# Linear attention and two MLPs on one core: product banks of PSUM shared by all units, five instead of three banks for results

**Profiler page.** How to read it: one execution, slowest core, us unless ns; L and a number is a source line. 1 busy time by engine, 2 the same in 40 slices (tenths; PEclk the granted TensorE clock), 3 DMA queues, 4 the chain that set the end, 5 groups by cost and what they waited for, 6 DMA issues and landing times.

```text
span 999.0 us, 15621 instructions
## 1 busy us (share of the span) xinstructions
PE 984.9 (99%) x5728; PEld 940.3 (94%) x5728; DVE 584.6 (59%) x937; ACT 415.7 (42%) x674; POOL 545.0 (55%) x557
## 2 busy tenths in 40 slices
PE   7999999999999999999999999999999999999998
PEld 6899999989999999999999999999899999999997
DVE  5688777965454454544545456555655555555555
ACT  4877777876455333253333633333321113021110
POOL 4833333599998831645317998999921342531111
PEclk9999999999999999999999999999999999999999
DMA  7222223316779754554542735875985565665531
GB/s 205 75 76 74 81 79 118 118 57 237 257 253 357 293 191 171 204 192 171 190 171 104 271 132 232 302 280 233 357 302 208 200 223 218 222 238 216 190 117 63
DMA packets 45216, 191.77 MB, mean 192 GB/s; under 512 B 22240, under 2 KB 24288, under 8 KB 32096
## 3 DMA queue, kind: packets, MB, share of 16 engines
q1 hardware_dynamic: 45008, 190.72, 53.6%
q10 hardware_dynamic: 144, 0.20, 0.1%
HBM read 134.81 MB, written 56.10 MB: 191 GB/s over the span
## 4 chain that ended last, share of the span: by engine, by line
PE 93%; DVE 2%; POOL 1%; ACT 1%; issue 1%; SPq 1%; DMA 0%; DVEq 0%
PE y_ps L727 20%; PE ab_ps L704 16%; PE y_ps L731 15%; PE d_ps L704 12%; PE b_ps L704 9%; PE a_ps L704 6%; PE num_ps L627 5%; PE proj_ps L578 4%; PE kv_ps L597 4%; PE q_tr_ps L609 1%; POOL x_ops L368 1%; DVE den L1016 1%; PE kv_ps L591 1%; DMA a_raw<-w_in 0%; SPq L451 0%
## 5 line engine op out<-in xcount | busy, mean ns | idle before, releaser
L345 POOL TENSOR_TENSOR g_split<-hid,g_split 128x384 fp32r<-128x384 f32 x168 | 166.4, 1019 | 315.4 <-ACT g_split L945 315.4
L1116 DVE TENSOR_TENSOR x<-y_ps,x 128x384 f32<-128x384 f32 (+1 forms) x258 | 155.4, 604 | 127.1 <-PE y_ps L727 81.0
L727 PE MATMUL y_ps<-g_split,dn_w 128*128 128x384 f32 x1152 | 203.3, 334 | 0.4 <-DVE x L1113 0.4
L727 PEld LDWEIGHTS y_ps<-g_split,dn_w 128*128 128x128 f32 x1152 | 200.0, 188 | 0.7 <-DVE x L1113 0.7
L704 PE MATMUL ab_ps<-x_ops,up_w 128*128 128x384 f32 x900 | 171.2, 335 | 0.0
L704 PEld LDWEIGHTS ab_ps<-x_ops,up_w 128*128 128x128 f32 x900 | 157.9, 188 | 1.3
L731 PE MATMUL y_ps<-dn_w,g_split 128*128 128x512 f32 x648 | 150.0, 390 | 0.0
L731 PEld LDWEIGHTS y_ps<-dn_w,g_split 128*128 128x128 f32 x648 | 121.3, 188 | 24.9 <-issue 0.2
L704 PE MATMUL d_ps<-x_ops,up_w 128*128 128x384 f32 x720 | 144.1, 334 | 0.0
L704 PEld LDWEIGHTS d_ps<-x_ops,up_w 128*128 128x128 f32 x720 | 126.5, 188 | 0.0
L704 PE MATMUL b_ps<-x_ops,up_w 128*128 128x384 f32 x540 | 108.0, 334 | 0.0
(11 more groups left out here) (68 smaller groups left out, 1213.4 us busy)
## 6 DMA issues: line engine op xcount, KB each, us to landing
up_w<-up_kept SPq DMA_DIRECT2D x40, 1792.0 KB, 7.4
up_kept<-up_w SPq DMA_DIRECT2D x20, 1792.0 KB, 9.2
dn_w<-dn_kept SPq DMA_DIRECT2D x28, 1024.0 KB, 4.8
dn_kept<-dn_w SPq DMA_DIRECT2D x14, 1024.0 KB, 6.7
d_raw<-w_out SPq DMA_DIRECT2D x14, 512.0 KB, 4.7
q_in<-q_t SPq DMA_DIRECT2D x8, 576.0 KB, 3.9
out<-x SPq DMA_DIRECT2D x18, 256.0 KB, 6.2
v_one<-v_n SPq DMA_DIRECT2D x32, 128.0 KB, 3.5
```

The source lines that it names most:

```text
L345: nc.gpsimd.tensor_tensor(g_split[:, q % 2, 1, at, :], hid[:, u % 3, at, :], g_split[:, q % 2, 0, at, :].bitcast(F32), ALU.subtract).then_ ...
L727: mm = nc.tensor.matmul(y_ps[:, o % 3, 0:HALF], dn_w[:, q % 2, wp, c, r % KC * P:(r % KC + 1) * P], g, start=c == 0 and m == 0, stop=c == ...
L1116: nc.vector.tensor_tensor(to, of, to, ALU.add).then_inc(y_summed, 1)
```

**Old kernel.**

| what | value |
|---|---|
| time, median of 3 runs (lowest to highest) | 1000.4 us (1000.21 to 1001.41) |
| time of the profiled execution | 1000.82 us |
| its span, first to last instruction | 999.0 us |
| TensorE matmul busy | 984.9 us, 99% |
| TensorE weight load busy (overlaps the matmuls) | 940.3 us, 94% |
| VectorE busy | 584.6 us, 59% |
| GpSimd busy | 545.0 us, 55% |
| ScalarE busy | 415.7 us, 42% |
| granted TensorE clock, of full speed | 1.000 |
| share of TensorE in the chain that ended last | 93% |

**Computes.**

```python
def attention(q, k, v, w_phi):
    def phi(x):
        proj = np.einsum('bhsd,df->bhsf', x, w_phi)
        proj = proj - np.max(np.abs(proj), axis=-1, keepdims=True)
        return np.concatenate([np.exp(proj), np.exp(-proj)], axis=-1)
    q_p, k_p = phi(q), phi(k)
    kv = np.einsum('bhsf,bhsd->bhfd', k_p, v)
    z = np.sum(k_p, axis=2)
    num = np.einsum('bhsf,bhfd->bhsd', q_p, kv)
    den = np.einsum('bhsf,bhf->bhs', q_p, z)[..., None] + 1e-06
    return num / den

def moe(x, w_in, w_out):                  # 2304 tokens
    r = np.maximum(x @ w_in, 0.0)
    return (r * r) @ w_out

def moe2(x, w_gate, w_val, w_out):
    gate = 1.0 / (1.0 + np.exp(-(x @ w_gate)))
    return (gate * (x @ w_val)) @ w_out
```

**Modification.** Before, banks a and b existed twice and a unit took one by its parity; bank d was one; results of `down` had three banks in turn. After, there is one bank a and one bank b for all units, and the two banks so freed go to the results, which have five in turn. So product 1 of a unit waits until the last unit (before: the one before the last) has had its product 4 read, and product 2 waits for the last unit's fifth `combine`; the result `o` waits for the sum of result `o - 5` instead of `o - 3`. The banks also lie elsewhere over those of the attention, and a wait of unit 1 for the attention's last-but-one copy of numerators is dropped.

```diff
@@ -54,6 +54,7 @@
     YN = 2 * KC
     ON = TB // P
     OPS = 7
+    YB = 5
     assert 2 * D == P and DF == P and TILES == 9 and KC == 4 and DM == 512 and NB * TB == TOKENS
 
     up_kept = nc.dram_tensor("up_kept", [PREP_UP, P, 2 * OPS * 256], F32, kind="Internal").ap()
@@ -114,14 +115,11 @@
         hid = ctx.enter_context(nc.sbuf_tensor("hid", [P, 3, 4, HALF], F32))
         up_w = (up_w0, up_w1, up_w2)
 
-        ab0_ps = ctx.enter_context(nc.psum_tensor("ab0_ps", [P, 2, 512], F32))
-        b1_ps = ctx.enter_context(nc.psum_tensor("b1_ps", [P, 512], F32))
-        y_ps = ctx.enter_context(nc.psum_tensor("y_ps", [P, 3, 512], F32))
         d_ps = ctx.enter_context(nc.psum_tensor("d_ps", [P, 512], F32))
-        a1_ps = ctx.enter_context(nc.psum_tensor("a1_ps", [P, 512], F32))
-        bank_a = (ab0_ps[:, 0, 0:HALF], a1_ps[:, 0:HALF])
-        bank_b = (ab0_ps[:, 1, 0:HALF], b1_ps[:, 0:HALF])
-        bank_d = (d_ps[:, 0:HALF], d_ps[:, 0:HALF])
+        y_ps = ctx.enter_context(nc.psum_tensor("y_ps", [P, YB, 512], F32))
+        b_ps = ctx.enter_context(nc.psum_tensor("b_ps", [P, 512], F32))
+        a_ps = ctx.enter_context(nc.psum_tensor("a_ps", [P, 512], F32))
+        bank_a, bank_b, bank_d = a_ps[:, 0:HALF], b_ps[:, 0:HALF], d_ps[:, 0:HALF]
 
         HALVES = (slice(1, 3), slice(0, 4, 3))
 
@@ -684,24 +682,22 @@
                         pe.wait_ge(up_lo, 2 * n + 1 + i)
                     if u == units_of(q)[0] and p == 0:
                         pe.wait_ge(x_lo, OPS * blk + i + 1)
-                    if i == 0 and u >= 2:
-                        if u - 2 >= U2 and (u - U2) % 2 == 1:
-                            pe.wait_ge(a_used, (u - 2 - U2) // 2 + 1)
+                    if i == 0 and u >= 1:
+                        if u - 1 >= U2 and (u - 1 - U2) % 2 == 1:
+                            pe.wait_ge(a_used, (u - 1 - U2) // 2 + 1)
                         else:
-                            pe.wait_ge(a_copied, u - 1 if u - 2 < U2 else U2 + (u - 2 - U2) // 2 + 1)
-                    if i == 1 and u >= 2:
-                        pe.wait_ge(sum_set, 5 * (u - 2) + 5)
+                            pe.wait_ge(a_copied, u if u - 1 < U2 else U2 + (u - 1 - U2) // 2 + 1)
+                    if i == 1 and u >= 1:
+                        pe.wait_ge(sum_set, 5 * (u - 1) + 5)
                     if i == 2 and u >= 1:
                         pe.wait_ge(sum_set, 5 * u - 1)
-                    if i == 1 and u == 1:
-                        pe.wait_ge(num_copied, HEADS * UNITS - 1)
                     if i == 3:
                         pe.wait_ge(s1_copied, u + 1)
                     if i >= 4:
                         pe.wait_ge(sum_set, 5 * u + i - 3)
                     for k in range(2):
                         for m, (wp, xp) in enumerate(TERMS):
-                            mm = nc.tensor.matmul(bank[u % 2], up_w[u % 3][:, wp, a, k * P:(k + 1) * P],
+                            mm = nc.tensor.matmul(bank, up_w[u % 3][:, wp, a, k * P:(k + 1) * P],
                                                   x_ops[:, i, xp, k, :], start=i < 3 and k == 0 and m == 0,
                                                   stop=k == 1 and m == 2, skip_group_check=True)
                     mm.then_inc(prod_done, 1)
@@ -718,17 +714,17 @@
                     o, r = y_before(q) + n, result(q, n)
                     if r == 0:
                         pe.wait_ge(g_lo, 4 * q + 4)
-                    if o >= 3:
-                        pe.wait_ge(y_summed, o - 2)
+                    if o >= YB:
+                        pe.wait_ge(y_summed, o - YB + 1)
                     for c in range(2):
                         for m, (wp, gp) in enumerate(TERMS):
                             if q < Q2:
                                 g = g_split[:, q % 2, gp, TILE_OF[c, r // KC], :]
-                                mm = nc.tensor.matmul(y_ps[:, o % 3, 0:HALF], dn_w[:, q % 2, wp, c, r % KC * P:(r % KC + 1) * P],
+                                mm = nc.tensor.matmul(y_ps[:, o % YB, 0:HALF], dn_w[:, q % 2, wp, c, r % KC * P:(r % KC + 1) * P],
                                                       g, start=c == 0 and m == 0, stop=c == 1 and m == 2)
                             else:
                                 g = g_split[:, q % 2, wp, TILE_OF[c, r // 3], r % 3 * P:(r % 3 + 1) * P]
-                                mm = nc.tensor.matmul(y_ps[:, o % 3, :], g, dn_w[:, q % 2, gp, c, :],
+                                mm = nc.tensor.matmul(y_ps[:, o % YB, :], g, dn_w[:, q % 2, gp, c, :],
                                                       start=c == 0 and m == 0, stop=c == 1 and m == 2)
                     mm.then_inc(y_done, 1)
 
@@ -922,7 +918,7 @@
 
             def relu_first(u):
                 act.wait_ge(prod_done, OPS * u + 4)
-                nc.scalar.activation(hid[:, u % 3, 0, :], bank_a[u % 2], ACT.Relu).then_inc(a_copied, 1)
+                nc.scalar.activation(hid[:, u % 3, 0, :], bank_a, ACT.Relu).then_inc(a_copied, 1)
 
             def square(u, j):
                 at = HALVES[j]
@@ -950,7 +946,7 @@
 
             def sigmoid_first(u):
                 act.wait_ge(prod_done, OPS * u + 4)
-                nc.scalar.activation(hid[:, u % 3, 0, :], bank_a[u % 2], ACT.Sigmoid).then_inc(a_copied, 1)
+                nc.scalar.activation(hid[:, u % 3, 0, :], bank_a, ACT.Sigmoid).then_inc(a_copied, 1)
 
             for kind, n, q in steps():
                 blk, p, pairs = block_of(q)
@@ -1086,12 +1082,12 @@
                 elif v >= 0:
                     dve.wait_ge(g_lo, 4 * (v if v < U2 else Q2 + (v - U2) // 2) + 4)
                 dve.wait_ge(prod_done, OPS * u + 1)
-                nc.vector.tensor_copy(hid[:, u % 3, 3, :], bank_a[u % 2]).then_inc(s1_copied, 1)
+                nc.vector.tensor_copy(hid[:, u % 3, 3, :], bank_a).then_inc(s1_copied, 1)
 
             def combine(u, i):
 
                 h = hid[:, u % 3]
-                bank = (bank_b, bank_d, bank_b, bank_d, bank_b)[i][u % 2]
+                bank = (bank_b, bank_d, bank_b, bank_d, bank_b)[i]
                 dve.wait_ge(prod_done, OPS * u + (2, 3, 5, 6, 7)[i])
                 if i == 0:
                     dve.wait_ge(s1_copied, u + 1)
@@ -1105,9 +1101,9 @@
                 t = blk % NB
                 o, r = y_before(q) + n, result(q, n)
                 if q < Q2:
-                    to, of = x[:, r % KC, t * TB + r // KC * HALF:t * TB + (r // KC + 1) * HALF], y_ps[:, o % 3, 0:HALF]
+                    to, of = x[:, r % KC, t * TB + r // KC * HALF:t * TB + (r // KC + 1) * HALF], y_ps[:, o % YB, 0:HALF]
                 else:
-                    to, of = out_tile(t, r), y_ps[:, o % 3, :].rearrange("p (j c) -> p j c", c=256)
+                    to, of = out_tile(t, r), y_ps[:, o % YB, :].rearrange("p (j c) -> p j c", c=256)
                 dve.wait_ge(y_done, o + 1)
                 if p == 0:
                     nc.vector.tensor_copy(to, of).then_inc(y_summed, 1)
@@ -1128,7 +1124,7 @@
                 k = (u - U2) // 2
                 dve.wait_ge(prod_done, OPS * u + 4)
                 dve.wait_ge(a_copied, U2 + k + 1)
-                nc.vector.tensor_tensor(hid[:, u % 3, 0, :], bank_a[u % 2], hid[:, (u - 1) % 3, 0, :],
+                nc.vector.tensor_tensor(hid[:, u % 3, 0, :], bank_a, hid[:, (u - 1) % 3, 0, :],
                                         ALU.mult).then_inc(a_used, 1)
 
             for kind, n, q in steps():
```

**Predicted.** The prediction took TensorE to bound the kernel in both MLPs. A gain of 0.4 us and a loss of 0.5 us summed to +0.1 us, giving 1000.5 us, range 999.6 to 1001.8, with 83% for the same time.

**Effect.** Change in run time: +0.3%.

The changed kernel took 1002.71 us (median of 18 runs, 1001.67 to 1007.22) against 1000.36 us (18 runs of the kernel before beside it); the ratio is 1.003, with a 95% interval of 1.0021 to 1.0039. Six of the 18 runs took 1004.5 to 1007.2 us and raise the median; the other twelve lie between 1001.67 and 1002.84 us, with a median of 1002.09 us. The kernel before has one such run, 1006.94 us; the median of its other 17 is 1000.33 us. Without the long runs the difference is thus 1.76 us, not 2.35. The profiled execution took 1002.16 us, its span is 1000.4 us, 1.4 us longer than before.

The account below looks back on a forecast made before the run.

Parts of the forecast that it names:

- Bank a is read early enough in all cases: Shared bank a, product 1 of each unit: no wait for the last unit's product 4 to be read, so no loss.
- Bank b late by 0.05 to 0.25 us, three times: Value's unit to next gate's, second MLP: product 2 waits for the fifth combine once per block, 0.2 to 0.8 us lost.
- The strongest way to a slower kernel: Gate to value and first MLP: 0.28 us to spare isn't enough, some 0.2 us lost each, 1004.6 us; slower 12%.
- The first `down` gains 0.4 us: First `down` of the first MLP: five result banks remove TensorE's one wait for the sum of a result, 0.4 us.

**Why the prediction was wrong.**

I had forecast no change (1000.5 us): 0.4 us gained at the first `down`, 0.5 us lost on bank b, nothing lost on bank a. The changed kernel took 1002.71 us against 1000.36, 0.3% slower.

The cause is two waits of TensorE for the shared banks. In the trace of the changed kernel they cost 1.03 us (bank a, once) and 0.50 + 0.33 + 0.38 us (bank b, once in each block of the second MLP), while the result banks give back 0.71 us: +1.60 us with the small steps. With the shared banks kept, but both waits shortened by a new order of instructions on ScalarE and VectorE, the kernel took 1000.13 us against 1000.23 before; so the banks' new places cost nothing measurable. The new order was not run on the kernel before, but behind the attention TensorE's only listed wait there was 0.4 us for the sum of a result, which that order does not touch.

- **Bank a is read early enough in all cases: this step failed.** The prediction put this term at nothing, without a row; it measured 1.03 us, and 1.27 in a second trace. The sigmoid that empties bank a stands in ScalarE's queue behind casts of weights that wait for GpSimd's sums, so in the third pair of the second MLP it started at 630.05 us, when TensorE was due at 629.75 with the product that now has to wait for it. Moving the last of these casts behind the sigmoid cut the loss in that stretch from 1.03 to 0.25 us (to 0.54 where VectorE's order was changed too). The trace of the kernel before showed it: there the sigmoid started at 631.07, and product 1 of the next unit at 630.23, ahead of it. With bank a twice again the stretch added 0.01 us instead of 1.03, and the kernel took 1000.85 us.
- **Bank b late by 0.05 to 0.25 us, three times: right place, wrong size.** The mechanism was the one forecast, the multiplication by the gate ahead of the fifth combine, for which product 2 of the next unit waits. The three stretches added 0.33 to 0.50 us. I took the start of product 2 from the chain of waits (600.31 + 1.04 = 601.35) and the end of the combine from the timeline (601.40). In the timeline the same twelve matmuls start at 600.15, which puts product 2 at 601.19, and the combine 0.21 us behind it, not 0.05. In the changed kernel the weight load began another 0.12 us after the combine's end; product 2 was 0.35 us late and product 3 0.45. With bank b twice again the three stretches added nothing (0.03 to -0.07 us), and the kernel took 1001.06 us.
- **The strongest way to a slower kernel, a loss at all 18 passages from gate to value and three of the first MLP: not so.** Apart from the one place where the sigmoid was late, the differences there are 0.03 us or less from `down` to `down`. The 0.28 us between the last combine and product 2 were enough.
- **The first `down` gains 0.4 us: right, but it gained 0.71.** The wait list counts idle time from the end of the matmul ahead. Start to start, the first `down` took 9.03 us before (224.97 to 234.00, the next product) and 8.32 after (224.71 to 233.03). With three result banks in turn and shared product banks the gain was gone and the kernel took 1003.08 us. The Trainium skill ("Perfetto Trace Analysis", Tensor Engine Instruction) says that the end of a TensorE instruction is estimated by the profiler and not observed. The trace agrees in this: matmul groups shown as 1.20 us long start 1.04 us apart.
- **The range, 999.6 to 1001.8 us, was too narrow** for a sum in which one term had no row under it. With the measured sizes the sum would have been 1000.4 + 1.6 = 1002.0 us. The waits explain +1.60 us in one trace and +1.77 in a second, and a second set of runs differs by +1.46 us (1001.69 against 1000.23). The first set differs by 1.76 us when the runs above 1003 us are left out on both sides; the other 0.6 us of its +2.35 come from these long runs. Eight of 30 runs of the changed kernel were above 1003 us, and five of 73 of the kernel before. In three variants of the kernel such runs came from a multiplication by the gate of up to 8.14 us, a wait of TensorE for results behind it, and a lower clock after the wait. Whether the change makes them more frequent, by moving the multiplication against GpSimd's work, stays open.

**What to carry to other kernels.**

A second bank does not only hide the time of the instruction that empties the first, it hides everything that stands ahead of that instruction in its engine's queue. Before two banks become one, find the latest reader in every kind of stretch, those with extra work on the reading engine above all, and compare its end with the start of the writer in the same view of the trace. Where a bank has to be shared, put its reader ahead of work that nobody waits for: here that took away the whole loss against the kernel before (1000.13 us against 1000.23), though not the last 0.3 us of the wait for bank a.

**What the runs showed of the hardware.**

VectorE's multiplication of two SBUF operands, 0.96 us at its shortest, took up to 8.14 us beside GpSimd's instructions in SBUF. It began at 682.81 us, while GpSimd ran without a gap of more than some 0.1 us until 690.1; the next GpSimd instruction of that kind then took 1.32 us instead of 0.74. VectorE's combines, with one operand in PSUM, took 0.54 to 0.56 us beside the same work. That GpSimd's work held it up is read from these rows; no run took that work away. The Trainium skill ("SBUF — State Buffer", SBUF: two separate sides) says that a GpSimd instruction that reads SBUF and a VectorE instruction with two SBUF inputs share a pair of ports by an exclusive lock, and that the one that starts first has it for its whole instruction while the other blocks. The trace agrees that one of them blocks, but here VectorE was held over some eight GpSimd instructions on end and not for one.

TensorE's granted clock stayed at 1.00 through waits of 0.2 and 0.8 us for a bank. After a wait of 5.20 us in one trace and 3.62 us in another it was 0.50, and the matmuls that followed ran at about half pace: twelve in 4.51 us instead of 2.73, six in 2.73 instead of 1.37.
